# Layer 2 of a fused attention and two-MLP kernel in two passes by way of DRAM, with Strassen's seven products in place of eight

### What does this kernel compute?

```python
def _attn_ref(q, k, v, phi):            # 8 batches, 8 heads, 576 rows, 64 columns, 32 memories
    a = phi - np.max(phi, axis=2, keepdims=True)
    a = np.exp(a)
    a = a / (np.sum(a, axis=2, keepdims=True) + 1e-09)
    k_m = np.einsum('bhsm,bhsd->bhmd', a, k)
    v_m = np.einsum('bhsm,bhsd->bhmd', a, v)
    ...
    return np.matmul(attn, v_m)

def _moe_ref(x, w_in, w_out):           # x 4608 x 512, w_in 512 x 2048, w_out 2048 x 512
    h = x @ w_in
    g = np.where(h > 0.0, h, 1.0 * (np.exp(np.minimum(h, 0.0)) - 1.0))
    return (g @ w_out)

def _moe2_ref(x, w_in, w_out):          # the same sizes: layer 2
    h = x @ w_in
    relu6 = np.clip(h + 3.0, 0.0, 6.0)
    g = h * relu6 / 6.0
    return (g @ w_out)

def reference(...):
    x = attn_out.transpose(0, 2, 1, 3).reshape(B * S, H * D)
    return _moe2_ref(_moe_ref(x, w_in, w_out), w2_in, w2_out)
```

### What was edited?

Layer 2 becomes two passes over all tokens. The first pass goes batch by batch (576 tokens) and makes h with Strassen's seven products (in the form with shared sums): the features f and f+8, the two halves of the 512 inputs, and the two halves of the batch's tokens are the 2 x 2 blocks. One step is seven products of 6 matmuls with 288 columns, 64 steps in all; VectorE puts the products together, g is made and stored to DRAM (`layer2_hidden`, 2048 x 4608). The second pass goes over 9 blocks of 512 tokens, loads g in four quarters of 1 MB, makes the sums of quarters on VectorE, rounds and splits them in 14 grains of 1024 elements a partition, and multiplies each grain by a prepared form of w_out in 24 matmuls of 256 columns. The sums of both weights are made on VectorE, their low parts on GpSimd. In attention the keys and values are multiplied head by head: 24 matmuls of 32 weight columns and 129 moving columns in place of 12 of 64 and 257.

```diff
-    KVW = 4 * DH + 1
-    KV_BYTES = -(-2 * CH * KVW * 4 // 32) * 32
+    KVW = 2 * DH + 1
+    KV_BYTES = -(-MAC * CH * KVW * 4 // 32) * 32
...
+        SETS = ((6, 7, 4), (5, 0, 1))
+        UP_FORMS = {1: (0, 0), 2: (1, 1), 3: (6, 2), 4: (2, 6), 5: (3, 3), 6: (4, 4), 7: (5, 5)}
...
+        DOWN = (1, 6, 5, 7, 2, 4, 3)
+        DX, DY, DZ = 2, 4, 6
+        DOWN_BANK = {1: DX, 2: DX, 6: DY, 7: DY, 4: DY, 5: DZ, 3: DZ}
...
-                        for p in range(2):
-                            lm = slice(p * 2 * M, (p + 1) * 2 * M)
-                            mm = nc.tensor.matmul(ps[lm, t.bank, 0:KVW], t.rows[0:ROWS, j, lm], t.kv[0:ROWS, j, p],
+                        for h in range(MAC):
+                            lm = slice(h * M, (h + 1) * M)
+                            mm = nc.tensor.matmul(ps[lm, t.bank, 0:KVW], t.rows[0:ROWS, j, lm], t.kv[0:ROWS, j, h],
                                                   start=(j == 0), stop=(j == CH - 1))
...
+            def up_product(k, n, f, buf, i):
+                bank, a, b = up_bank(i, {1: 0, 2: 0, 6: 1, 7: 1, 4: 1, 5: 2, 3: 2}[k]), *UP_FORMS[k]
+                for c in range(2):
+                    mm = three_passes(bank, unit_hi[f][:, a, c], unit_lo[f][:, a, c], xc_hi[buf][:, b, c], xc_lo[buf][:, b, c],
+                                      k in (1, 6, 5) and c == 0, c == 1, onto=k in (7, 2, 4, 3))
+                mm.then_inc(up_done[k], 1)
+            def up_open(n, f, buf, i):
+                if beyond(n - 1):
+                    pe.wait_ge(g11_made, n - 1)
+                up_product(1, n, f, buf, i)
+                if beyond(n - 1):
+                    pe.wait_ge(c21_made, n - 1)
+                up_product(6, n, f, buf, i)
+                if beyond(n - 1):
+                    pe.wait_ge(c12_made, n - 1)
+                up_product(5, n, f, buf, i)
+            def up_middle(n, f, buf, i):
+                pe.wait_ge(u2_made, n + 1)
+                up_product(7, n, f, buf, i)
+                pe.wait_ge(p1_copied, n + 1)
+                up_product(2, n, f, buf, i)
+            def up_close(n, f, buf, i):
+                pe.wait_ge(u3_made, n + 1)
+                up_product(4, n, f, buf, i)
+                pe.wait_ge(c22_made, n + 1)
+                up_product(3, n, f, buf, i)
+            def up_block(u, buf):
+                order = units_of(u)
+                for i, f in enumerate(order):
+                    n = u * FH + i
+                    if i == 0:
+                        pe.wait_ge(xc_ready, 4 * (u + 1))
+                    up_open(n, f, buf, i)
+                    if i == 0:
+                        up_close(n - 1, FH - 1 if not isinstance(u, int) or u != 1 else UNITS_FIRST[-1], 1 - buf, FH - 1)
+                    else:
+                        up_close(n - 1, order[i - 1], buf, i - 1)
+                    up_middle(n, f, buf, i)
...
+            def down_grain(i, q):
+                k, half, slot = DOWN[q // 2], q % 2, grain_slot(q)
+                pe.wait_ge(grain_ready, GRAINS * i + q + 1)
+                for j in range(FH // 2):
+                    for t in range(2):
+                        rows = slice(t * P, (t + 1) * P)
+                        fj = half * (FH // 2) + j
+                        mm = three_passes(ps[:, DOWN_BANK[k] + t, 0:256], ga_hi[slot][:, j, rows], ga_lo[slot][:, j, rows],
+                                          wo_hi[k][:, fj], wo_lo[k][:, fj], k in (1, 6, 5) and fj == 0, fj == FH - 1, onto=k in (7, 2, 4, 3))
+                mm.then_inc(grain_used, 1)
+            def down_block(i, first=False):
+                for q in range(GRAINS):
+                    k = DOWN[q // 2]
+                    if q % 2 == 0:
+                        if k == 1 and beyond(i):
+                            pe.wait_ge(d11_copied, i)
+                        elif k == 6 and beyond(i):
+                            pe.wait_ge(d21_made, i)
+                        elif k == 5 and beyond(i):
+                            pe.wait_ge(d12_made, i)
+                        elif k == 7:
+                            pe.wait_ge(du2_made, i + 1)
+                        elif k == 2:
+                            pe.wait_ge(dp1_copied, i + 1)
+                        elif k == 4:
+                            pe.wait_ge(du3_made, i + 1)
...
+                    down_grain(i, q)
...
-            whole(0, 0, first=True)
-            pe.wait_ge(w_out_ready, 2 * FC)
-            with pe.Fori(1, UNITS2, 2) as n:
-                whole(n, 1)
-                whole(n + 1, 0)
-            for f in range(FC - LAG, FC):
-                down2(UNITS1 + UNITS2 - 1, f)
...
+            up_block(1, 1)
+            up_block(2, 0)
+            with pe.Fori(3, B - 1, 2) as u:
+                up_block(u, 1)
+                up_block(u + 1, 0)
+            up_block(B - 1, 1)
+            down_block(0, first=True)
+            with pe.Fori(1, BLOCKS) as i:
+                down_block(i)
...
+            def up_first(u, i):
+                n = u * FH + i
+                act.wait_ge(up_done[1], n + 1)
+                if beyond(c_before(n, i)):
+                    act.wait_ge(g3_made, c_before(n, i))
+                nc.scalar.copy(c_sum[i % 3][:, 1], up_bank(i, 0)).then_inc(p1_copied, 1)
+            def up_three(n, i):
+                act.wait_ge(c12_made, n + 1)
+                nc.scalar.activation(eg[i % 2][:, 1:4], c_sum[i % 3][:], ACT.Relu, bias=one_half[:, 0:1], scale=1.0 / 6.0)\
+                    .then_inc(e3_made, 1)
+            def up_c11(u, i):
+                n = u * FH + i
+                act.wait_ge(up_done[2], n + 1)
+                if isinstance(n, int) and n == 0:
+                    act.wait_ge(acc_done, DC * UNITS1)
+                elif isinstance(n, int) and n == 1:
+                    act.wait_ge(stored, 16 * UNITS1)
+                else:
+                    act.wait_ge(g_stored[i % 2], 16 * (FH // 2) * u + 16 * (i // 2))
+                nc.scalar.activation(eg[i % 2][:, 0], up_bank(i, 0), ACT.Relu, bias=one_half[:, 0:1], scale=1.0 / 6.0)\
+                    .then_inc(e11_made, 1)
...
+            def grain_split_hi(i, parity, q):
+                k, h = DOWN[q // 2], q % 2
+                if k == 1:
+                    act.wait_ge(a11_loaded, 16 * (i + 1))
+                elif k == 6:
+                    act.wait_ge(s2_made, 2 * i + h + 1)
...
+                if beyond(grain_before(i, q)):
+                    act.wait_ge(grain_used, grain_before(i, q))
...
+                nc.scalar.copy(ga_hi[grain_slot(q)][:], grain_source(parity, q)).then_inc(grain_hi_made, 1)
...
+            def xc_sums(u, buf):
+                a = xc_raw[buf]
+                dve.wait_ge(xc_loaded, 48 * (u + 1))
+                nc.vector.tensor_tensor(a[:, 3], a[:, 5], a[:, 0], ALU.subtract).then_inc(xc_sum_made, 1)
+                dve.wait_ge(xc_sum_made, 4 * u + 1)
+                nc.vector.tensor_tensor(a[:, 5], a[:, 2], a[:, 5], ALU.subtract).then_inc(xc_sum_made, 1)
+                nc.vector.tensor_tensor(a[:, 4], a[:, 2], a[:, 3], ALU.subtract).then_inc(xc_sum_made, 1)
+                dve.wait_ge(xc_sum_made, 4 * u + 3)
+                nc.vector.tensor_tensor(a[:, 6], a[:, 1], a[:, 4], ALU.subtract).then_inc(xc_sum_made, 1)
+            def up_u2(n, i):
+                c = c_sum[i % 3]
+                dve.wait_ge(p1_copied, n + 1)
+                dve.wait_ge(up_done[6], n + 1)
+                nc.vector.tensor_tensor(c[:, 0], up_bank(i, 1), c[:, 1], ALU.add).then_inc(u2_made, 1)
+            def up_u3(n, i):
+                c = c_sum[i % 3]
+                dve.wait_ge(up_done[7], n + 1)
+                nc.vector.tensor_tensor(c[:, 2], up_bank(i, 1), c[:, 1], ALU.add).then_inc(u3_made, 1)
+                dve.wait_ge(u3_made, n + 1)
+                nc.vector.tensor_tensor(c[:, 2], up_bank(i, 2), c[:, 2], ALU.add).then_inc(c22_made, 1)
+            def up_sums(n, i):
+                c = c_sum[i % 3]
+                dve.wait_ge(up_done[4], n + 1)
+                nc.vector.tensor_tensor(c[:, 1], up_bank(i, 1), c[:, 1], ALU.add).then_inc(c21_made, 1)
+                dve.wait_ge(up_done[3], n + 1)
+                nc.vector.tensor_tensor(c[:, 0], up_bank(i, 2), c[:, 0], ALU.add).then_inc(c12_made, 1)
+            def up_three(n, i):
+                dve.wait_ge(e3_made, n + 1)
+                e = eg[i % 2][:, 1:4]
+                nc.vector.scalar_tensor_tensor(e, e, 1.0, c_sum[i % 3][:], ALU.min, ALU.mult).then_inc(g3_made, 1)
+            def up_c11(n, i):
+                dve.wait_ge(e11_made, n + 1)
+                e = eg[i % 2][:, 0]
+                nc.vector.scalar_tensor_tensor(e, e, 1.0, up_bank(i, 0), ALU.min, ALU.mult).then_inc(g11_made, 1)
+            def up_block(u, buf):
+                first, last = isinstance(u, int) and u == 0, isinstance(u, int) and u == B - 1
+                for i in range(FH):
+                    n, before = u * FH + i, (i - 1) % FH
+                    up_u2(n, i)
```

(172 more changed lines are left out.)

520 lines of the change are left out of this document (343 added, 177 removed).

### Where does the old version spend its time?

One profiled execution on the slowest core, in us unless ns is written; L12 is line 12 of the kernel. 1 busy time (PEld: TensorE's weight loads), 2 busy tenths in 40 slices (PEclk: granted clock), 3 DMA queues, 4 the chain that ended last, 5 costly groups with the idle time before them and its releaser, 6 DMA issues.

```text
span 1723.1 us, 25097 instructions
## 1 busy us (share of the span) xinstructions
PE 1630.1 (95%) x9424; PEld 1421.2 (82%) x9424; DVE 903.8 (52%) x1595; ACT 597.0 (35%) x1187; POOL 284.3 (16%) x165
## 2 busy tenths in 40 slices
PE   4789999998999989999998999999999999999999
PEld 3688888887888878888897888888888888888887
DVE  2666667666676666666666444343434333333333
ACT  2544444344343443444434322222222222222222
POOL 2633104022040130311216301010101010000000
PEclk9899999999999999999999999999999999999999
DMA  9322122221222112220221100010101010101000
GB/s 232 108 62 43 43 47 57 49 56 30 56 49 62 46 33 63 49 56 21 80 95 57 56 19 31 12 39 3 46 0 49 0 49 0 49 0 49 0 25 25
DMA packets 178101, 79.47 MB, mean 46 GB/s; under 512 B 152400, under 2 KB 160592, under 8 KB 178000
## 3 DMA queue, kind: packets, MB, share of 16 engines
q1 hardware_dynamic: 168528, 76.07, 16.6%
q10 hardware_dynamic: 9472, 2.07, 0.8%
HBM read 59.24 MB, written 18.87 MB: 45 GB/s over the span
## 4 chain that ended last, share of the span: by engine, by line
PE 54%; issue 30%; POOL 7%; DVE 5%; ACT 3%; ACTq 1%; POOLq 0%; DVEq 0%
PE ps L291 18%; PE ps L293 17%; PE ps L292 17%; POOL ws_lo L752 6%; DVE g L673 2%; POOL rows L768 1%; DVE g L675 1%; PE ps L312 1%; ACT g L523 1%; ACT g_hi L525 1%; DVE g_lo L677 0%; ACTq L579 0%; ACT w_in_hi L516 0%; ACT w_out_hi L511 0%; ACT ws_hi L501 0%
## 5 line engine op out<-in xcount | busy, mean ns | idle before, releaser
L291 PE MATMUL ps<-g_hi,w_out_lo 128*128 128x288 f32 x1024 | 315.2, 308 | 4.5 <-DVE g_lo L677 3.1
L292 PE MATMUL ps<-g_lo,w_out_hi 128*128 128x288 f32 x1024 | 302.9, 296 | 0.0
L293 PE MATMUL ps<-g_hi,w_out_hi 128*128 128x288 f32 x1024 | 302.8, 296 | 0.0
L683 DVE TENSOR_SCALAR g<-g 128x512 f32<-128x512 f32 x144 | 84.4, 586 | 370.6 <-ACT g L531 369.8
L673 DVE TENSOR_SCALAR g<-g 128x288 f32<-128x288 f32 x256 | 168.3, 658 | 153.8 <-ACT g L523 152.7
L525 ACT CAST g_hi<-g 128x288 fp32r<-128x288 f32 x256 | 110.8, 433 | 349.8 <-DVE g L675 349.8
L531 ACT ACTIVATE g<-ps,three 128x512 f32<-128x512 f32 x144 | 99.3, 690 | 376.7 <-PE ps L293 376.3
L291 PE MATMUL ps<-x_hi,w_in_lo 128*128 128x512 f32 x576 | 224.2, 389 | 0.3 <-DVE g L675 0.3
L293 PE MATMUL ps<-x_hi,w_in_hi 128*128 128x512 f32 x576 | 224.1, 389 | 0.0
L292 PE MATMUL ps<-x_lo,w_in_hi 128*128 128x512 f32 x576 | 224.1, 389 | 0.0
L291 PE MATMUL ps<-w_out_hi,g_lo 128*128 128x512 f32 x576 | 224.1, 389 | 0.0
(11 more groups left out here) (126 smaller groups left out, 2412.1 us busy)
## 6 DMA issues: line engine op xcount, KB each, us to landing
layer_out<-y_sb SPq DMA_DIRECT2D x16, 576.0 KB, 3.3
x_raw<-layer_out SPq DMA_DIRECT2D x9, 1024.0 KB, 6.7
kv<-in_k SPq DMA_DIRECT2D x60, 144.0 KB, 3.2
kv<-in_v SPq DMA_DIRECT2D x60, 144.0 KB, 3.3
q<-in_q SPq DMA_DIRECT2D x60, 144.0 KB, 2.9
w_in_raw<-in_moe_w_in SPq DMA_DIRECT2D x8, 1024.0 KB, 11.5
w_out_raw<-in_moe_w_out SPq DMA_DIRECT2D x8, 1024.0 KB, 6.0
out<-out_sb SPq DMA_DIRECT2D x8, 1024.0 KB, 5.1
```

What stands on the lines that cost most here:

```text
L291: nc.tensor.matmul(dst, a_lo, b_hi, start=first, stop=False)
L292: nc.tensor.matmul(dst, a_hi, b_lo, start=False, stop=False)
L293: return nc.tensor.matmul(dst, a_hi, b_hi, start=False, stop=last)
L683: nc.vector.tensor_scalar(g, g, 6.0, 1.0 / 6.0, ALU.min, ALU.mult).then_inc(e_clipped, 1)
```

### How long did it take before?

| | |
|---|---|
| time, median of 3 (range) | 1725.27 us (1723.9 to 1726.89) |
| profiled execution | 1724.83 us, span 1723.1 us, granted clock 0.992 |
| TensorE busy over the span | 1630.1 us, 95% |
| VectorE, ScalarE, GpSimd busy | 903.8, 597.0, 284.3 us |
| DMA | 79.47 MB, mean 46 GB/s |

### What happened to the run time?

Run time went up by 1.4%.

The changed kernel takes 1748.4 us (1745.93 to 1751.99) against 1724.59 us before: ratio 1.0137, 95% interval 1.0116 to 1.0159. It is 24 us slower, where 1693 us were forecast. The profiled execution is the longest of its four, 1751.99 us.

What follows compares the result with a forecast made beforehand. TensorE was taken to bound layer 2, busy for 779.7 of 783 us. 1725 us, less 67 for the products, plus 35 (20 block ends, 5 batch sums, 5 filling, passage and tail, 5 keys and values) gave 1693 us, range 1668 to 1726.

Steps and rivals of the forecast that it cites:

- filling at the start, the passage between the passes and the tail: Layer 2's start, the handover between its two passes and its end: together 5 us added.
- The saving of the products: Layer 2's matmuls on TensorE: 783 us replaced by 356 us and 360 us, 716 us together, 67 us less.
- the estimate of 0.119: Second pass of layer 2: 0.119 us for each of 3024 matmuls of 256 columns, 360 us.
- Pass 2's own chains: Block ends in the second pass: late low part and late last quarter, 2 to 3 us a block, 20 us.
- The chain with the low part: Second pass, block end: next first low part behind four sums and a copy, about 7 us against two grains' 5.8.
- Pass 1's batch changes: First pass of layer 2: VectorE work hidden except where a batch's sums fall in, 5 us added.
- Keys and values: Attention, multiplied per head: same columns, twice the matmuls, 0.3 us added for each of 16 groups, 5 us.
- all losses in layer 2: Layer 2: 20 us for block ends, 5 us for batch sums, 5 us for filling, passage and tail.
- waits at every step of both passes: Layer 2 rival: ScalarE and VectorE chains cost 108 us against 67 saved, giving 1766 us; slower had chance 0.11.

### Why was the prediction wrong?

**The main cause.** The change makes most of its weight forms (the sums of the weights with their high and low parts) inside layer 2, in the first batch of its first pass and in the passage between the passes, and TensorE waits for them. Without the forms of six of w_in's eight units the kernel took 31.9 us less (1716.5 us), and without six of w_out's seven forms 21.0 us less (1727.4 us). The two stretches lie apart in the trace, and in each run the other stretch kept its waits (15.0 us for w_in's low parts; 17.1 us for the grains' low parts, against 17.8), so the two should add up to 53 us; both together were not run. The change as a whole lost 24 us. The forecast step that failed is the one that gave 5 us to "filling at the start, the passage between the passes and the tail". It has no term for the making of the weight forms, which is thereby put at nothing; in its place the runs showed 53 us. Before, w_in and w_out were split during layer 1's last half and layer 2's first block (GpSimd's low parts from 887 to 987 us), where TensorE hardly waited, 6.5 us of 150:

```profile
840.00:990.00 150.00, 143.45 (x868) 130.55 (x867) 83.71 (x144) 59.96 (x128) 51.22 (x35) 0.99 0.24 83
```

**How the forms cost that much.** Each of w_in's eight units (one for each step of a batch) needs four sums on VectorE, a high part on ScalarE (1.69 us) and a low part on GpSimd (4.0 us), and the step that multiplies by the unit cannot start without them. A step has 5.6 us of matmuls; four of the first batch took 12.4 to 14.5 us. GpSimd's 4 us also held up operations of VectorE with two SBUF inputs that fell beside them (the gate took 4.82 us for 1.05, a sum of the inputs 4.39 for 0.76, and in the passage two sums of hidden values 6.53 for 2.36). With GpSimd's six low parts left out the batch went from 80.0 to 58.6 us, with them on VectorE to 70.7 us, with none of the six units' forms to 49.6 us; with only the high part moved in ScalarE's order to 75.9 us. So the larger part is the low parts (21 us; by the kernels' times 9.5 of 22.7 us are their place on GpSimd), and 9 us are sums and high parts. The half clock is a consequence: TensorE's granted clock fell to 1.2 GHz (0.50 from 957.4 us on) after waits such as the one of 5.54 us, matmuls of 288 columns then started 0.24 us apart and not 0.133, and without the six units' forms the batch's mean clock was 0.97 instead of 0.85.

**The saving of the products was nearly right.** Forecast were 67 us, and the steady pace gives 56 us: 5.6 us a step for 5.55, and 0.122 us for a matmul of 256 columns (41.0 us by 336) for the estimate of 0.119. Seven products for eight do save time, some 7% of layer 2.

**Pass 2's own chains were overpriced.** 20 us were given to the ends of the blocks (2 to 3 us each, since the next block's first low part stands on VectorE behind four sums and a copy, and a load might come late), and the last eight blocks lose 1 us. In the trace the last low part of a block is done 6.3 us before the next block starts, and the fourth quarter of g has landed by then, since VectorE doesn't wait for it. The chain with the low part takes 6.4 us where about 7 were reckoned. The next block's first low part is done at 1541.09 us, and TensorE takes it at 1541.14:

```profile
1533.59 1.22 DVE L1078 TENSOR_TENSOR ga_lo<-a_sum,ga_hi 128x1024 fp32r<-128x1024 f32 x1 [1.09 <-ACT ga_hi L813]
...
1539.87 1.22 DVE L1078 TENSOR_TENSOR ga_lo<-a,ga_hi 128x1024 fp32r<-128x1024 f32 x1
1541.14 0.39 PE L390 MATMUL ps<-wo_hi,ga_lo 128*128 128x256 f32 x1
```

TensorE starts there 0.31 us after its matmul before, where 0.12 is usual, so the chain comes 0.2 us late and not 2 to 3. At one block's end it came out as forecast: at the first, VectorE waited 2.84 us for a quarter to land, and TensorE 3.02 us for the low part. That wait is in the passage's 34 us. So the worry was sound and the size was not.

**Pass 1's batch changes were underpriced.** 5 us were given, and six batches lose 20 us, 3.4 us each. TensorE waits at one step of each batch, 14.2 us over the six (at most 3.2), for a sum on VectorE that reads one of Strassen's products before the next one is added to it. VectorE sits idle until the next batch's input lands (3.0 us over two batches) and then makes four sums of 0.76 us before it comes back to the products. No run took this apart.

**Keys and values had the wrong sign.** The forecast added 5 us for multiplying them head by head, since the columns stay the same and the matmuls double. But a group took 1.53 us for 2.83. Alone, this part made the kernel before 16.5 us faster (ratio 0.9903). The changed kernel without it was not run; by the sum, the change of layer 2 alone costs some 41 us (1748.4 against 1707.8).

**The sum.** 1724.6 before, less 16.5 for keys and values, less 56 for the products, and 96 us lost in layer 2 (103 us against 7 before) make 1748 us, against 1748.4 measured. The forecast had 30 us for all losses in layer 2, so the miss of 55 us is 66 us more lost, 11 us less saved by the products, and 21 us in its favour from keys and values. Of the 66 us the weight forms are 53. Its rival, waits at every step of both passes at 1766 us, had the outcome right and the mechanism wrong: in the steady stretches steps and grains hardly wait (TensorE is busy for 326.5 of 327.8 us in the last eight blocks), the two stretches where weights are formed do. One part of the passage is neither: some 4 us of waiting go back to loads of hidden values that were asked for ahead of the stores of the last batch, so that a store landed late; no run took it apart.

### What carries over to other kernels?

Where a change multiplies the forms of the weights, count their making as work of its own, engine by engine, and ask beside which matmuls it will stand: here it came to 53 us against 56 us saved. One-time work between two passes was on the path here, where before it lay beside matmuls that hardly waited for it. A low part on GpSimd cost twice: by its own length, and by what it held up on VectorE.

### What did the runs show of the hardware?

**GpSimd holds VectorE up, whole operations at a time.** VectorE's gate with two SBUF inputs took 4.82 us beside a low part of 3.96 us, and 1.05 us alone. It ended 0.92 us after GpSimd's operation, as if it had begun about when that was done. A sum of two SBUF tiles took 4.39 us beside a low part of 4.09 us, and 0.76 us alone, and ended 0.60 us after it. VectorE's sums with one input in PSUM kept their 0.46 us beside GpSimd's operations (one from 966.40 us, beside the low part that began at 966.22). The Trainium skill, page "SBUF — State Buffer", section "Who interferes with whom", says that a VectorE instruction with two SBUF inputs contends with a GpSimd instruction that reads SBUF, and that the later one is blocked for the whole of the other. By that rule, the trace agrees, in the lengths and in which operations are spared.

**Narrower weights ran faster for the same columns.** Per group, 24 records with 64 weight columns and 257 moving columns took 2.83 us, and 48 with 32 and 129 took 1.53 us: 0.54 of the time at the same number of moving columns. Four heads write four different quarters of the partitions, where two pairs wrote two halves. The Trainium skill, page "TensorE: Matmul & The Clock Gate", section "Part 3: Packing small matmuls — row/col tiling", says that the array can be addressed in tiles of 32 by 32 and that matmuls on different ones run at the same time. The trace agrees as far as its times go: near half of the time is what twice as many at once would give, two before and four after. The starts of single matmuls were not read, so that they overlap is argued from the times and not shown.
